# Change of layers: two weight units loaded in place, weight rounding behind the activation's, four weight units' low parts on GpSimd

## The edit

Units 10 and 11 are loaded straight into the place of their own low parts (`wi2_raw` lies over `wi2_lo`), as soon as the last chunk's input is ready, with no staging slot; units 12 to 15 then follow 8 and 9 in the slots. In the last group of layer 1 ScalarE rounds a weight unit behind the activation's high part of the same step, where it stood ahead of it, and at the start of layer 2 unit 15 is rounded behind the four activation parts. The low parts of units 8, 10, 14 and 15 go from VectorE to GpSimd; those of 9 and 11 stay on VectorE, one step later than before.

```diff
--- before.py
+++ after.py
@@ -39,7 +39,7 @@
     LAG = 2
     H_BANKS = 2
     SLOTS = 5
-    POOL_UNITS = (0, 2, 3, 5, 7)
+    POOL_UNITS = (0, 2, 3, 5, 7, 8, 10, 14, 15)
     assert L == P and REM == 64 and HB * E <= 512 and QH * L == 512 and 2 * GT == 512
 
 
@@ -112,6 +112,7 @@
     wi_size = 3 * DF * 4
     wi2_hi = place("wi2_hi", [P, 3, DF], F32R, mix_at)
     wi2_lo = place("wi2_lo", [P, 3, DF], F32R, mix_at + wi_size)
+    wi2_raw = place("wi2_raw", [P, 3, DF], F32, mix_at + wi_size)
     assert mix_at + 2 * wi_size <= nc.sbuf_usable_end, (mix_at + 2 * wi_size, nc.sbuf_usable_end)
     wo_size = FT * DM * 4
     wo2_hi = place("wo2_hi", [P, FT, DM], F32R, wi_at)
@@ -151,6 +152,7 @@
     v_ones = s("v_ones")
     top_split = s("top_split")
     stage_in = [s(f"stage{n}_in") for n in range(SLOTS)]
+    place_in = [s(f"place{n}_in") for n in range(2)]
 
     scanned = s("scanned")
     gate_rows = s("gate_rows")
@@ -221,7 +223,7 @@
         inward, u = (n % 2 == 0, n // 2) if second == 0 else (n < WU, n % WU)
         if inward:
             c = slice(u * 512, (u + 1) * 512)
-            raw = stage[:, slot, :].rearrange("p (t n) -> p t n", t=3)
+            raw = wi2_raw[:, :, c] if slot is None else stage[:, slot, :].rearrange("p (t n) -> p t n", t=3)
             moves = [(raw[:, 0:2, :], w_in[0:2 * P, c].rearrange("(t p) n -> p t n", p=P)),
                      (raw[0:REM, 2, :], w_in[2 * P:DM, c]),
                      (raw[REM:P, 2, :], w_in[2 * P:DM, c])]
@@ -231,14 +233,24 @@
         return moves, raw, vhi[:, u * FU:(u + 1) * FU, :], vlo[:, u * FU:(u + 1) * FU, :]
 
     def slot_of(n):
+
+        if n in (10, 11):
+            return None
         return n % SLOTS if n < 2 * WU else n % 2
+
+    def signal_of(n):
+        return place_in[n - 10] if slot_of(n) is None else stage_in[slot_of(n)]
 
 
     landed, before, count, user = {}, {}, [0] * SLOTS, [None] * SLOTS
     for n in range(4 * WU):
-        count[slot_of(n)] += 16 * len(weight_unit(n)[0])
-        landed[n] = count[slot_of(n)]
-        before[n], user[slot_of(n)] = user[slot_of(n)], n
+        moved = 16 * len(weight_unit(n)[0])
+        if slot_of(n) is None:
+            landed[n], before[n] = moved, None
+        else:
+            count[slot_of(n)] += moved
+            landed[n] = count[slot_of(n)]
+            before[n], user[slot_of(n)] = user[slot_of(n)], n
 
     def wait_split(eng, n, half=1):
 
@@ -249,11 +261,11 @@
         if before[n] is not None:
             wait_split(eng, before[n])
         for dst, src in weight_unit(n)[0]:
-            eng.dma_start(dst, src).then_inc(stage_in[slot_of(n)], 16)
+            eng.dma_start(dst, src).then_inc(signal_of(n), 16)
 
     def split_high(eng, n):
 
-        eng.wait_ge(stage_in[slot_of(n)], landed[n])
+        eng.wait_ge(signal_of(n), landed[n])
         _, raw, hi, _ = weight_unit(n)
         eng.activation(hi, raw, ACT.Copy).then_inc(w_high, 1)
 
@@ -345,7 +357,10 @@
             loads_qk(c)
             loads_tok(c)
 
-        for n in range(8, 16):
+        for n in range(8, 10):
+            load_weights(sp, n)
+        sp.wait_ge(x_ready, 2 * G)
+        for n in range(10, 16):
             load_weights(sp, n)
 
         def store(g):
@@ -403,6 +418,8 @@
                 for i, step in splits:
                     if step == k:
                         split_low(pool, i)
+                if c is None and k in (1, 3):
+                    split_low(pool, 8 + k - 1)
                 if c is not None and k == 1:
                     weigh_keys(c, False)
 
@@ -418,7 +435,11 @@
                 pool.tensor_tensor(act2_lo[:, half, p, :], hid[:, p, :], act2_hi[:, half, p, :],
                                    ALU.subtract).then_inc(low2, 1)
 
-        with pool.Fori(0, G) as g:
+        split_low(pool, 14)
+        low_parts(0, 0)
+        split_low(pool, 15)
+        low_parts(1, 1)
+        with pool.Fori(1, G) as g:
             low_parts(2 * g, 0)
             low_parts(2 * g + 1, 1)
 
@@ -498,8 +519,6 @@
                 tanh(g, k)
                 if k == NP - 1:
                     next_high(c, 0)
-                if c is None and k < 4:
-                    split_high(act_, 8 + k)
                 if k == 0 and splits:
                     weights_from_rows(c, 0)
                 high_part(g, k)
@@ -509,6 +528,8 @@
                 for i, step in splits:
                     if step == k:
                         split_high(act_, i)
+                if c is None and k < 4:
+                    split_high(act_, 8 + k)
                 if c is not None and k == 0:
                     output_gate(c)
                 if n is not None and k == 2:
@@ -587,8 +608,8 @@
 
         exps(0, True)
         logs_and_tanhs(0)
+        highs_of(0, 0, True)
         split_high(act_, 15)
-        highs_of(0, 0, True)
         x2_high(1)
         exps(1)
         logs_and_tanhs(1)
@@ -830,8 +851,8 @@
                     if step == k:
                         split_low(dve, i)
                 if c is None:
-                    if k < 4:
-                        split_low(dve, 8 + k)
+                    if k in (2, 4):
+                        split_low(dve, 8 + k - 1)
                     if k == 5:
                         dve.wait_ge(kept, 2)
                         gather(0, True)
@@ -911,9 +932,7 @@
         dve.wait_ge(kept, 1 + G)
         clips(0, True)
         gather(1, False)
-        split_low(dve, 14)
         products(0)
-        split_low(dve, 15)
         x2_low(1)
         clips(1)
         products(1)
```

## The computation

```python
def _moe_ref(x, w_in, w_out):        # layer 1: w_in 320 x 2048, w_out 2048 x 320
    h = x @ w_in
    g = h - np.tanh(h)
    return (g @ w_out).astype(np.float32)

def _moe2_ref(x, w_in, w_out):       # layer 2: the same sizes
    h = x @ w_in
    sp = np.where(h > 20.0, h, np.log1p(np.exp(np.minimum(h, 20.0))))
    g = h * np.tanh(sp)
    return (g @ w_out).astype(np.float32)
```

## Baseline

| | us |
|---|---|
| median of 3 runs | 460.07 (459.71 to 461.88) |
| the profiled execution, its own time | 462.28 |
| its span in the trace | 460.5 |
| TensorE busy (matmul) | 442.9 (96%) |
| VectorE busy / ScalarE busy / GpSimd busy | 271.8 / 277.2 / 148.1 |
| mean granted TensorE clock, share of full speed | 0.987 |
| TensorE's waits for GpSimd's layer 2 low part: total, longest | 4.1, 2.6 |
| TensorE's waits for GpSimd's layer 1 low part: total, longest | 2.8, 2.3 |
| a w_in part's load, issue to landing, median | 7.0 |
| undisturbed pace of TensorE, 246 to 248 us | 18 matmuls in 2 us |

### Its profile

One profiled execution on the slowest core, in us unless ns is written; L12 is line 12 of the kernel. 1 busy time (PEld: TensorE's weight loads), 2 busy tenths in 40 slices (PEclk: granted clock), 3 DMA queues, 4 the chain that ended last, 5 costly groups with the idle time before them and its releaser, 6 DMA issues.

```text
span 460.5 us, 9585 instructions
## 1 busy us (share of the span) xinstructions
PE 442.9 (96%) x3515; PEld 433.3 (94%) x3515; DVE 271.8 (59%) x558; ACT 277.2 (60%) x476; POOL 148.1 (32%) x123
## 2 busy tenths in 40 slices
PE   7999789999999999999997998999999999999996
PEld 6889788999999999999997997999999999999996
DVE  5452787658567755834657467748454654666450
ACT  3658435624642652452255379987897779777980
POOL 2256342422322042142212400444413452254223
PEclk9999999999999999999998999899999999999999
DMA  6839150034015013800005330000000000000000
GB/s 176 223 108 277 60 191 0 3 93 146 0 46 190 0 42 91 240 2 0 1 2 141 111 115 0 1 2 30 1 30 0 0 28 0 0 28 0 28 1 28
DMA packets 14890, 28.06 MB, mean 61 GB/s; under 512 B 1616, under 2 KB 7504, under 8 KB 14864
## 3 DMA queue, kind: packets, MB, share of 16 engines
q1 hardware_dynamic: 14576, 27.05, 19.9%
q10 hardware_dynamic: 288, 0.66, 0.5%
HBM read 25.71 MB, written 2.00 MB: 60 GB/s over the span
## 4 chain that ended last, share of the span: by engine, by line
issue 49%; PE 35%; POOL 6%; ACT 5%; DVE 3%; POOLq 0%; ACTq 0%; DVEq 0%
PE bank L1038 15%; PE bank L1030 14%; POOL act_lo L211 3%; POOL act_lo L418 2%; PE bank L998 2%; PE bank L1080 1%; POOL kw L387 1%; DVE wi_lo L268 1%; PE bank L971 1%; PE bank L1014 1%; DVE act L761 1%; PE bank L1141 1%; ACT decay L453 1%; ACT wi_hi L258 1%; PE bank L1072 1%
## 5 line engine op out<-in xcount | busy, mean ns | idle before, releaser
L1030 PE MATMUL bank<-x_lo,wi_hi 128*128 128x256 f32 x576 | 155.3, 284 | 0.0
L1038 PE MATMUL bank<-wo_hi,act_hi 128*128 128x320 f32 x384 | 121.9, 317 | 7.5 <-POOL act_lo L418 4.1
L1038 PE MATMUL bank<-wo_lo,act_hi 128*128 128x320 f32 x384 | 119.9, 312 | 0.0
L1038 PE MATMUL bank<-wo_hi,act_lo 128*128 128x320 f32 x384 | 119.8, 312 | 0.0
L1030 PE MATMUL bank<-x_hi,wi_hi 128*128 128x256 f32 x384 | 111.4, 290 | 0.0
L1030 PEld LDWEIGHTS bank<-x_lo,wi_hi 128*128 128x128 f32 x576 | 111.0, 193 | 0.0
L1030 PE MATMUL bank<-x_hi,wi_lo 128*128 128x256 f32 x384 | 109.0, 284 | 0.0
L418 POOL TENSOR_TENSOR act_lo<-hid,act_hi 128x512 fp32r<-128x512 f32 x48 | 66.7, 1423 | 123.2 <-ACT act_hi L581 123.2
L211 POOL TENSOR_TENSOR act_lo<-act,act_hi 128x512 fp32r<-128x512 f32 x42 | 54.6, 1300 | 158.2 <-ACT act_hi L480 156.1
L1038 PEld LDWEIGHTS bank<-wo_hi,act_hi 128*128 128x128 f32 x384 | 73.5, 192 | 9.1 <-issue 5.9
L1030 PEld LDWEIGHTS bank<-x_hi,wi_hi 128*128 128x128 f32 x384 | 74.0, 193 | 0.9 <-DVE wi_lo L268 0.2
(11 more groups left out here) (107 smaller groups left out, 590.5 us busy)
## 6 DMA issues: line engine op xcount, KB each, us to landing
stage<-w_out SPq DMA_DIRECT2D x8, 640.0 KB, 5.9
stage<-w_in SPq DMA_DIRECT2D x8, 512.0 KB, 7.0
decay<-neg_top_rows SPq DMA_DIRECT2D x8, 512.0 KB, 3.8
stage<-w_in SPq DMA_DIRECT2D x16, 128.0 KB, 7.7
ks<-k_t SPq DMA_DIRECT2D x12, 160.0 KB
qs<-q_t SPq DMA_DIRECT2D x12, 160.0 KB
kt<-k_tok SPq DMA_DIRECT2D x6, 320.0 KB, 5.6
out<-out_sb SPq DMA_DIRECT2D x12, 160.0 KB, 1.8
```

The costliest lines, as they stand in the source:

```text
L1030: last = pe.matmul(dst, w, x, start=(n == 0), stop=(n == len(parts) - 1))
L1038: last = pe.matmul(acc[b][:, 0:DM], a[:, t], w[:, j, :], start=(first and n == 0), stop=(last_tile and n == 2))
```

## Measured

Run time went down by 1.1%.

| | before | changed |
|---|---|---|
| median, us | 459.89 (458.75 to 461.88, 4 runs) | 455.74 (454.36 to 457.6, 4 runs) |
| profiled execution, its own time, us | 462.28 | 457.6 |
| its span, us | 460.5 | 455.8 |
| mean granted TensorE clock | 0.987 | 0.969 |

The ratio of the times is 0.9892, 95% interval 0.9852 to 0.9932: the change makes the kernel 1.1% faster, about 5 us by the ratio and 4.2 by the medians.

The account below looks back on a forecast made before the run. TensorE, busy 96% of the span, was taken to bound the kernel; 2.4 us for certain waits plus about 1.4 us for clock dips made 3.8, so 456.3 us, range 453.6 to 458.9.

Parts of the forecast that it names:

- dips of the clock: TensorE at about half clock after its waits at 248 to 251 and 286 to 288 us, each losing roughly 1.5 us.
- The step about GpSimd: Last group of layer 1: unit 8 between low parts 0 and 1 makes TensorE wait about 1.5 us, replacing 2.3.
- the waiting term: Change of layers, TensorE's certain waits: 0.8 + 0.5 + 1.1 = 2.4 us saved.
- The step about the clock: Both places at the change of layers: 3 us back if 1.5 us waits leave the clock alone; about 1.4 booked.
- The rival that fell: GpSimd's two units delay next low parts, 3 us together, a dip after each: 461 us; chance of slower 0.04.

## Review

### Why the prediction was right

The forecast was 456.3 us (453.6 to 458.9), as a sum of 2.4 us less waiting and 1.4 us for dips of the clock that might not come. The measured time was 455.74 us, the ratio 0.9892. The mechanism was as forecast; two sizes were off, both to the low side.

**Main cause.** TensorE, busy 96% of the span, waits less at the change of layers, and its clock no longer falls there. In the two traces its waits at the change of layers went from 5.4 us (0.5, 2.3 and 2.6) to 2.5 (0.9 and 1.6), which is 2.9 us. The half clock behind the two long ones (the clock granted was 0.50 of full speed) cost another 3.0 us before: the 12 matmuls behind the first wait took 3.29 us against 1.86 after the change, the 48 behind the second 8.66 against 7.11. After the change the clock was 1.00 at both places. 2.9 and 3.0 are the 5.9 us by which the two stretches became shorter (34.8 to 31.5 us and 190.8 to 188.2).

**Which part of the change did it.** The early load of units 10 and 11 is the main part in layer 1. Alone in the kernel before, it cut the group by 4.0 us, to 30.8; taken out of the changed kernel, it made the group 2.7 us longer, most of the 3.3 that the whole change gains there. Rounding the activation ahead of the weights does nothing on its own (460.59 us against 460.02, ratio 0.9992, interval 0.9958 to 1.0026), since ScalarE then stands 4.1 us for unit 10 one instruction later; beside the early load it is worth 1.1 us. Rounding unit 15 behind layer 2's first activation parts is worth 2.5 us in the trace: putting it back in front brought the wait from 1.6 to 2.5 us and the half clock with it. The medians of those two kernels differ by 1.5 us, and their intervals overlap.

**The step about GpSimd.** The forecast said that the move of unit 8's low part to GpSimd would make a new wait of 1.5 us, since it stands ahead of low part 1. The wait came, at that place and by that chain, and measured 0.9. Counted from the group's start, the chain ended 0.3 us earlier than forecast and TensorE wanted low part 1 some 0.4 us later: the forecast put a step of 28 matmuls at 3.2 us, and it takes 3.68. So the first place gave 1.4 us and not 0.8, and this is where the waiting term fell short: 2.9 us less waiting, not 2.4. With all four low parts back on VectorE the group had no wait, took 30.1 us against 31.5, and the kernel ran in 453.94 us, ratio 0.9858 (0.98 to 0.9917). By starts of matmuls, 1.2 of these 1.4 us are the wait for low part 1 with the restart behind it, and 0.2 a short stall at low part 3. So by the traces this part of the change is a loss, of 1.4 us in the group and 1.3 over both stretches, hidden by the gain of the others. The intervals of the two ratios overlap, so the times alone don't prove it. The forecast took the move as given and never priced the alternative, though VectorE's slack could be read from the same profile.

**The step about the clock.** This was the term furthest off. The forecast priced the two dips at 3 us, and 3.0 is what they had cost; but it gave "somewhat under even" that waits of 1.5 us leave the clock alone, and booked 1.4. No wait of 0.9 to 1.6 us, in any of the traces, had a dip behind it at these two places. By the traces the sum would have been 2.9 and 3.0, 5.9 us. The time of 455.74 us still fell close to 456.3, because the medians show only 4.2 of these 5.9 us, and that is luck as far as the number goes.

**Why the medians show less than the traces.** The gain is 4.2 us by the medians, 5.0 by the ratio (its interval allows 3.1 to 6.8), 5.9 in the two stretches of the two traces, 4.7 in those executions as wholes. There are two likely reasons, and neither was shown, as only one execution of each kernel was traced. First, the stretch in front, where nothing changed, took 232.7 to 236.1 us in the eight traces, and medians of four runs carry that. Second, a long wait is not always followed by a dip: a wait of 2.7 us in the kernel with the new rounding order alone had none. That kernel's ten times fall into five from 458.4 to 459.8 us and five from 461.3 to 462.2. The kernel before, in its 44 runs beside the experiments, falls into 27 from 458.3 to 460.9 us and 17 from 461.5 to 463.9; the traced execution, which had both dips, took 462.28. So most executions of the kernel before may have had one dip and not two.

**The rival that fell.** The way to a slower kernel was that GpSimd's two units would each push later low parts beyond TensorE's slack, 3 us together with a dip each. Only unit 8 did, by 0.9 us and with no dip. Unit 10's low part took 4.4 us, and low part 3 came about when TensorE wanted it, which cost 0.2 us.

### What to carry to other kernels

An engine that works in order stalls everything behind the transfer it waits for, so look first at when that transfer can be issued and what buffer holds it back; reordering the engine's own work only moves the stall to the next instruction. Price an idle time on TensorE with the slow stretch that follows it, not alone: shortening a wait from 2.6 to 1.6 us was worth 2.6 us here. When a change has four parts, price each against leaving it out: the three that helped hid one that cost 1.4 us in its stage of the trace. And compare traces stage by stage: here a stage that no edit touched differed by up to 3.4 us between them.

### What the runs showed of the hardware

TensorE's granted clock (2.4 GHz at 1.00, 1.2 GHz at 0.50) at these two places: behind waits of 0.9 to 1.6 us it never fell (ten waits in five kernels: the changed one, and the changed one with the load, the order, unit 15's place or the four low parts put back). Behind waits of 2.3 to 2.6 us it fell in all five cases traced (twice before; once each with unit 15 put back in front, the load alone and the order alone), and behind one of 2.7 us it did not. At full clock 12 matmuls of 320 columns behind a wait took 1.86 us, at half clock 3.29. A wait of 1.6 us can have the half clock behind it elsewhere: near the start of the kernel with unit 15 put back in front, TensorE waits for q's load,

```profile
10.89 3.79 PE L990 MATMUL bank<-qs,ks 40*128 40x128 f32 x32 [1.57 <-DMA qs<-q_t]
```

and PEclk is 0.79 from 10 to 11 us and 0.50 from there on. So the length of the wait alone does not decide it, and 1.6 us is not a safe length in general. The Trainium skill, page "TensorE: Matmul & The Clock Gate", section "What's actually happening", calls the hardware's observation window "free-running", not tied to the kernel's start, so that the same kernel can meet it differently from run to run; the 2.7 us case is compatible with that, and no run here tests it.

VectorE and GpSimd lengthen each other's two-input subtractions. Low parts of half a unit, on VectorE with the four low parts put back on it (durations in ns, min/median/max):

```profile
L280 DVE TENSOR_TENSOR wi_lo<-wi_raw,wi_hi x4: 944/1507/2073, 246.6 to 251.0; 128x768 fp32r<-128x768 f32 x4
```

and on both engines in the changed kernel:

```profile
L280 POOL TENSOR_TENSOR wi_lo<-wi_raw,wi_hi x2: 1847/2206/2564, 248.3 to 250.9; 128x768 fp32r<-128x768 f32 x2
L280 DVE TENSOR_TENSOR wi_lo<-wi_raw,wi_hi x2: 1831/1942/2053, 253.0 to 254.7; 128x768 fp32r<-128x768 f32 x2
```

A half took 0.94 us at the least on VectorE, and 1.83 and 2.05 where GpSimd subtracted beside both halves of unit 11; GpSimd's halves of unit 10 took 2.56 us, beside the end of VectorE's unit 9, and 1.85, beside almost nothing, against 1.82 at the median before. The Trainium skill, page "SBUF — State Buffer", section "Who interferes with whom", says that a VectorE instruction with two SBUF inputs contends with a GpSimd instruction that reads SBUF. These rows agree with it. So the load that moves to GpSimd comes off VectorE only in part: between the traces with the four low parts on VectorE and the changed one, GpSimd's busy time rose from 148.3 to 162.7 us and VectorE's fell only from 271.5 to 265.4.
